# Products of zeros on TensorE ahead of the first projection and between the two projections of the first pair

**Profile.** One profiled execution on the slowest core, in us unless ns is written; L12 is line 12 of the kernel. 1 busy time (PEld: TensorE's weight loads), 2 busy tenths in 40 slices (PEclk: granted clock), 3 DMA queues, 4 the chain that ended last, 5 costly groups with the idle time before them and its releaser, 6 DMA issues. The chain is left out here.

```text
span 914.5 us, 15609 instructions
## 1 busy us (share of the span) xinstructions
PE 890.8 (97%) x6032; PEld 796.8 (87%) x6032; DVE 582.7 (64%) x732; ACT 409.4 (45%) x675; POOL 221.2 (24%) x222
## 2 busy tenths in 40 slices
PE   6899999999889999999999999999999999999998
PEld 6778788888679999999999998989888988989887
DVE  3555555455576666566757688876787776766652
ACT  3545444444633444334533463544544444634333
POOL 0100000000554324432433225332162313113100
PEclk9999999999999999999999999999999999999999
DMA  5535434445241114211231234121223212141201
GB/s 184 159 99 160 133 112 149 136 118 172 88 141 47 48 46 142 90 48 47 99 131 47 70 115 143 65 93 47 111 97 131 77 52 87 47 139 69 70 23 70
DMA packets 62023, 89.19 MB, mean 98 GB/s; under 512 B 29840, under 2 KB 40464, under 8 KB 61200
## 3 DMA queue, kind: packets, MB, share of 16 engines
q1 hardware_dynamic: 61968, 88.45, 29.3%
HBM read 74.13 MB, written 14.30 MB: 97 GB/s over the span
## 5 line engine op out<-in xcount | busy, mean ns | idle before, releaser
L861 PE MATMUL banks<-xc,wc 128*128 128x384 f32 x2016 | 411.4, 339 | 6.1 <-DVE c L1052 2.7
L861 PEld LDWEIGHTS banks<-xc,wc 128*128 128x128 f32 x2016 | 360.0, 188 | 30.4 <-issue 5.5
L941 ACT COPY s<-banks 128x384 f32<-128x384 f32 x144 | 69.2, 481 | 235.9 <-PE banks L861 235.8
L156 POOL TENSOR_TENSOR w_raw<-w_raw 128x256 f32<-128x256 f32 x48 | 36.9, 769 | 440.1 <-DMA w_raw<-in_w_units 440.1
L1052 DVE TENSOR_TENSOR c<-s,banks 128x384 f32<-128x384 f32 x144 | 79.6, 553 | 95.9 <-PE banks L861 59.5
L187 DVE TENSOR_TENSOR wc<-w_raw,wc 128x1024 fp32r<-128x1024 f32 x96 | 117.3, 1230 | 23.1 <-ACT wc L181 23.1
L1061 DVE TENSOR_TENSOR pg<-c,pg 128x384 fp32r<-128x384 f32 x120 | 91.5, 767 | 44.2 <-ACT pg L948 43.4
L905 PE MATMUL banks<-wprod_hi,pg 128*128 128x512 f32 x432 | 113.0, 393 | 0.0
L905 PE MATMUL banks<-wprod_lo,pg 128*128 128x512 f32 x432 | 112.2, 393 | 0.0
L948 ACT CAST pg<-c 128x384 fp32r<-128x384 f32 x120 | 61.9, 515 | 95.2 <-DVE c L1109 55.8
L883 PE MATMUL banks<-pg,wprod_hi 128*128 128x256 f32 (+1 forms) x384 | 97.7, 338 | 1.6 <-DVE pg L1061 1.6
(11 more groups left out here) (64 smaller groups left out, 922.1 us busy)
## 6 DMA issues: line engine op xcount, KB each, us to landing
w_raw<-in_w_units SPq DMA_DIRECT2D x48, 384.0 KB, 3.9
wo_raw<-in_w_out SPq DMA_DIRECT2D x24, 512.0 KB, 3.5
w_raw<-in_w_units SPq DMA_DIRECT2D x48, 128.0 KB, 3.9
k_raw<-in_kT SPq DMA_DIRECT2D x16, 320.0 KB, 3.1
q_raw<-in_qT SPq DMA_DIRECT2D x16, 320.0 KB, 4.1
stage<-r_dram SPq DMA_DIRECT2D x32, 144.0 KB, 3.0
x_raw_dram<-stage SPq DMA_DIRECT2D x16, 288.0 KB, 3.3
x_raw<-x_raw_dram SPq DMA_DIRECT2D x3, 1536.0 KB, 6.7
```

The costliest lines, as they stand in the source:

```text
L861: last = pe.matmul(bank, ff.wc[u % 2][:, w, i, k * P:(k + 1) * P], x[:, a, k, :], start=(i in (P1, P2, P5) and t == 0 and k == 0), stop=(t ...
L941: act.copy(out[:, :], y_bank).then_inc(copied, 1)
```

**Timings so far.**

- median of 3 runs: 915.22 us (914.06 to 917.04)
- profiled execution, its own time: 916.32 us
- its span, first to last instruction: 914.5 us
- mean granted TensorE clock over the span: 0.998
- PE (matmul) busy: 890.8 us, 97%
- PEld (weight load) busy: 796.8 us, 87%
- DVE (VectorE) busy: 582.7 us, 64%
- ACT (ScalarE) busy: 409.4 us, 45%
- POOL (GpSimd) busy: 221.2 us, 24%
- DMA, mean: 98 GB/s

**Reference program.**

```
def phi(x):
    proj = einsum('bhsd,df->bhsf', x, w_phi)
    proj = proj - max(abs(proj), axis=-1, keepdims=True)
    return concatenate([exp(proj), exp(-proj)], axis=-1)
q_p, k_p = phi(q), phi(k)
kv  = einsum('bhsf,bhsd->bhfd', k_p, v)
z   = sum(k_p, axis=2)
num = einsum('bhsf,bhfd->bhsd', q_p, kv)
den = einsum('bhsf,bhf->bhs', q_p, z)[..., None] + 1e-06
x   = num / den                      # then as (2304 tokens) x 512
h   = ((x @ w1) * (x @ w2)) @ w3 @ w_out
out = (maximum(h @ w_in, 0) ** 2) @ w_out2
```

**Change tried.** GpSimd writes zeros into the first 128 columns of `zq` and raises a new semaphore, `zeros_written`. TensorE waits for it and then multiplies these zeros by themselves 10 times, ahead of its wait for w_phi. It does the same 14 times more inside `first_half` of pair 0, ahead of the wait for q and for `zk_done`. The results go to the first 128 columns of `ps_w`, a bank that `w_product` overwrites from pair 3 on; nothing reads them.

```
+IDLE_FIRST, IDLE_LATER = 10, 14
...
         def _(pool):
+            pool.memset(zq[:, 0, :], 0.0).then_inc(zeros_written, 1)
             for s in range(2):
                 pool.memset(vs[s][:, :, :, :], 0.0).then_inc(v_framed, 1)
...
+            def idle(count):
+                for _ in range(count):
+                    pe.matmul(ps_w[:, 0:P], zq[:, 0, :], zq[:, 0, :], start=True, stop=True, skip_group_check=True)
...
                 if w:
                     w_product(*w)
+                if not previous(n):
+                    idle(IDLE_LATER)

                 pe.wait_ge(q_loaded[s], 16 * (turn + 1))
                 pe.wait_ge(zk_done, n + 1)
...
+            pe.wait_ge(zeros_written, 1)
+            idle(IDLE_FIRST)
             pe.wait_ge(phi_loaded, 16)
             first_half(0, 0, 0)
```

More of the change, by code:

```diff
@@ L329, in attention @@
         ident_loaded = sem("ident_loaded")
+        zeros_written = sem("zeros_written")
         v_framed = sem("v_framed")
```

**Effect.** The kernel needs nearly the same time, 0.35% less.

The changed kernel takes 912.44 us (median of 18 runs, 909.79 to 917.26), the kernel before 915.30 in the same rounds (18 runs, 912.28 to 919.20). The ratio is 0.9965, 95% interval 0.9949 to 0.9981: faster by 0.35%, or 3.2 us. The profiled execution took 911.51 us with a span of 908.8, against 916.32 and 914.5.

The account below looks back on a forecast made before the run. TensorE, with records for 97% of 914.5 us, bounds the kernel. Gains of 2.0, 0.94 and 0.84 sum to 3.8 us; leaning from 2.0 to 3.8 it took 3.5, so 915.22 becomes 911.7; range 910.0 to 915.8.

Parts of the forecast that it names:

- TensorE is slow at the start though the column reads 1.00: Until about 19.4 us TensorE runs at 1.2 GHz, not 2.4; k's projection takes 2.50 us against 1.39 later.
- Price of a product of zeros: One 128x128 by 128-column product on TensorE costs 0.43 us at the lower clock level, 0.23 at the higher.
- The rise at 4.6: TensorE's clock rises at 4.6 us, after 3.6 us of products of zeros starting at about 1.0.
- the forecast's bounds of 2.0 and 4.4: Gain in us: 2.0 with the clock's rise at 8.4, 4.4 with a rise as early as 2.9.
- the 5.0 estimated from it: Clock rise at about 5.0 us by the skill's figure, making the gain less by some 0.1 us.
- The second group is hidden by 0.1 us: The fourteen products between pair 0's projections end at 9.45, costing q's projection 0.1 us against VectorE's release at 9.3.
- the 10.5 that the prediction had named as a sign of being wrong: The fourteen products between the projections ending past 10.5 us would show the prediction wrong.
- The path behind: After q's projection, `zq` releases the transposes at 13.8; gains 2.0, 0.94 and 0.84 us put pair 1's k projection at 17.0.
- The whole shift reaches the end: From 20.77 us nothing is tied to wall-clock time, so the 3.8 us lead at pair 1 lasts to the end.
- Zeros do raise the clock: Answers the rival that products of zeros leave the starting clock low: 919.3 us, 4.1 slower; chance 0.10.
- The late rise: Rival at the start: clock rises late or products cost over 0.43; gain 2.0 or less, 913.2 to 915; within shared 0.28.
- The moved drop: Rival: the clock's drop at 255.0 lengthens or vanishes, gain 1.8 or 5.2 us; the unlucky half within shared chance 0.28.

Follow-up runs that it names:

- both edits at the end of attention: Unread products at attention's end, and GpSimd's sums waiting for VectorE's read of pair 14's den: on the changed kernel 910.60 us, on the kernel before 914.64.
- the other profile without zeros at the start: Kernel before, without products of zeros, plus unread products at attention's end and the wait of GpSimd's sums: 914.64 us, ratio 0.9987.
- the ten alone: Changed kernel with the ten products at the start kept and the fourteen between the projections removed: 913.95 us, ratio 0.9980 to the kernel before.

**Why the prediction was right, and where it was not.**

The forecast was 911.7 us, a gain of 3.5; the measured ratio 0.9965 is 3.2 us, and with both edits at the end of attention the difference is 4.0. The mechanism is as told. That the number is so close is in part luck: it rests on one value of the rise with the zeros, 4.6, and on one without, 19.46, and both have a spread of 2 to 3 us.

- *TensorE is slow at the start though the column reads 1.00*: right. The first record of the higher level is at 19.46 in the trace before; after, the transposes take 0.86 instead of 1.73.
- *Price of a product of zeros*, 0.43 and 0.23: right (4.34 / 10 and 3.2 / 14). They start at 1.00, as forecast.
- *The rise at 4.6*: an early value taken for the value. The profile of the change has 7.15; over the six profiles with ten products from 1.00 and the second group (one of them with ones, that of 3.90) it is 3.90, 4.04, 4.55, 6.25, 7.13 and 7.15, of one and the same program start. The projection of k of pair 1 then starts at 16.81, 16.89, 17.13, 17.89, 18.31 and 18.32: 0.46 us later per us of rise. Against 20.77 that is a lead between 2.45 and 4.0 us, inside the forecast's bounds of 2.0 and 4.4; against the other profile without zeros at the start (19.84) it is 1.5 to 3.0. The forecast read the 7.4 us of the profile before as the price of products 65 columns wide; the same work took 5.4 in the other profile. The Trainium skill (TensorE: Matmul & The Clock Gate, What you observe) has about 4 us, give or take half a microsecond; the 5.0 estimated from it lies inside this spread, but that play does not cover it.
- *The second group is hidden by 0.1 us*: nearly. In the profile of the change the projection of q started at 10.94, 0.3 us behind the release of a VectorE that had finished at 10.49. The group ended at 10.82, past the 10.5 that the prediction had named as a sign of being wrong: that sign hung on the rise at 4.6, and with a rise at 7.15 it came though the kernel was faster.
- *The path behind*: right. VectorE's `zq` ends last before the transposes (TensorE idle for 0.65 us, its weight loads for 0.84), and 17.0 was forecast where 17.13 came at that rise.
- *"The whole shift reaches the end"*: this step failed for single executions. How landings and instructions fall together changes what arrives: VectorE's instructions behind GpSimd's sums (the small one 1.7 to 1.8 us instead of 0.2 to 0.3, the two at 270 us 2.2 instead of about 1), and where in the waits around 240 to 255 the lower level comes. In the five profiles with the small one, 1.5 to 3.5 us of lead were gone at `xt`. In the median the gain is there all the same.
- *Rivals.* Zeros do raise the clock: in two profiles (rises at 4.04 and 4.55, projections of k at 4.86 and 5.11) TensorE had multiplied nothing else before. The late rise was there in some executions and costs a share of the gain, not all of it. The moved drop was there, but not as forecast: the prediction expected it near 251, 3.5 us ahead of 255, and it came at 242.67, behind the wait at the start of the dense layers; in three other profiles it came there and again near 255.

**What to carry to other kernels.**

When the same instruction takes twice as long at the start as later, TensorE's clock is the cause to look for, whatever the column says, and unread products in its waits are a cheap remedy; they must bridge the next wait too, or the gain can be lost, as it was in the profile of the ten alone. Size them to end before the data land: seven rather than ten moved the landmark by 0.6 us here, though no time shows it. Judge such a change by a landmark in the trace over several executions, of the kernel before as well: two profiles of the same start without the zeros lie 0.9 us apart at it, and 3 us in 915 are no more than what one collision near the middle makes.

**What was not expected of the hardware.**

- With the same ten products at the start the rise came 2.9 to 6.15 us after the first (3.0 to 6.15 with zeros); without them it came at 17.47 and 19.46 in two profiles of one and the same start.
- A wait of 2.95 us at the start was followed by 10.2 us at the lower level (9.80 to 20.04), although TensorE was busy in 9.7 of them with pair 0's projection of q, sums and transposes; behind the falls at 242.7 and 255 it was 3.4 us, under the products of the dense layers, and in three other profiles 6.8 us behind a fall at about 242.
- VectorE's instruction of 9 columns lasted to the end of a GpSimd sum of 768 columns: 1.84, 1.83, 1.80, 1.79 and 1.67 us in five profiles, 0.17 to 0.32 where it came at another time.
